# A first expert tile chosen during attention and computed beside the sort of a mixture-of-experts kernel

**Profiler page.** How to read it: one execution, slowest core, us unless ns; L and a number is a source line. 1 busy time by engine, 2 the same in 40 slices (tenths; PEclk the granted TensorE clock), 3 DMA queues, 4 the chain that set the end, 5 groups by cost and what they waited for, 6 DMA issues and landing times.

```text
span 1104.6 us, 20734 instructions
## 1 busy us (share of the span) xinstructions
PE 1059.6 (96%) x7552; PEld 925.4 (84%) x7552; DVE 553.0 (50%) x1394; ACT 379.6 (34%) x608; POOL 294.4 (27%) x348
## 2 busy tenths in 40 slices
PE   5999993999999999999999989999999999999998
PEld 4788882899999999999999978888888888888886
DVE  6577778621142211112411136676667766776665
ACT  3766641311141211122411213433343333433342
POOL 2787402264446510001101001211112121212110
PEclk8999996899999999999999999999999999999999
DMA  8877515661133111211111011111111111111110
GB/s 282 341 282 279 208 58 226 223 248 55 45 117 115 43 53 47 50 38 38 57 47 58 19 40 38 38 47 38 47 38 47 38 47 38 42 43 38 47 39 29
DMA packets 45834, 100.15 MB, mean 91 GB/s; under 512 B 15584, under 2 KB 18656, under 8 KB 45280
## 3 DMA queue, kind: packets, MB, share of 16 engines
q1 hardware_dynamic: 24832, 51.17, 12.6%
q0 software_dynamic: 9728, 28.39, 8.3%
q10 hardware_dynamic: 11232, 20.01, 4.9%
HBM read 65.80 MB, written 33.76 MB: 90 GB/s over the span
## 4 chain that ended last, share of the span: by engine, by line
PE 91%; DVE 5%; issue 2%; ACT 1%; DMA 1%; SPq 0%; POOL 0%; POOLq 0%; ACTq 0%; DVEq 0%
PE bank L996 7%; PE bank L998 7%; PE bank L997 7%; PE bank L1083 6%; PE bank L1013 6%; PE bank L1012 6%; PE bank L1017 6%; PE bank L1088 6%; PE bank L1084 6%; PE bank L1064 6%; PE bank L1060 6%; PE bank L1059 6%; PE bank L893 4%; PE bank L866 3%; PE bank L1074 3%; PE bank L876 2%
## 5 line engine op out<-in xcount | busy, mean ns | idle before, releaser
L1565 DVE SCALAR_TENSOR_TENSOR reluT_lo<-bank,reluT_hi 128x512 fp32r<-128x512 f32 x76 | 51.9, 691 | 311.8 <-ACT reluT_hi L1254 310.0
L996 PE MATMUL bank<-xT_hi,w_hi 128*128 128x256 f32 x608 | 172.1, 283 | 1.4 <-DVE xT_lo L1558 1.4
L998 PE MATMUL bank<-xT_hi,w_lo 128*128 128x256 f32 x608 | 172.1, 283 | 0.0
L997 PE MATMUL bank<-xT_lo,w_hi 128*128 128x256 f32 x608 | 172.1, 283 | 0.0
L1012 PE MATMUL bank<-w_hi,reluT_hi 128*128 128x512 f32 x304 | 120.2, 395 | 0.0
L996 PEld LDWEIGHTS bank<-xT_hi,w_hi 128*128 128x128 f32 x608 | 116.6, 192 | 2.3 <-issue 1.6
L1013 PE MATMUL bank<-w_lo,reluT_hi 128*128 128x512 f32 x304 | 118.5, 390 | 0.0
L997 PEld LDWEIGHTS bank<-xT_lo,w_hi 128*128 128x128 f32 x608 | 116.6, 192 | 0.7
L998 PEld LDWEIGHTS bank<-xT_hi,w_lo 128*128 128x128 f32 x608 | 116.7, 192 | 0.0
L1083 PE MATMUL bank<-wout_hi,hidT_hi 128*128 128x512 f32 x288 | 115.5, 401 | 1.0 <-ACT hidT_hi L1336 1.0
L1084 PE MATMUL bank<-wout_lo,hidT_hi 128*128 128x512 f32 x288 | 112.6, 391 | 0.0
(11 more groups left out here) (207 smaller groups left out, 1991.0 us busy)
## 6 DMA issues: line engine op xcount, KB each, us to landing
raw<-in_moe_w_dram SPq DMA_DIRECT2D x6, 2048.0 KB, 9.4
y_slot<-y_res ACTq DMA_DIRECT2D x38, 256.0 KB, 2.0
k_raw<-in_k_dram SPq DMA_DIRECT2D x12, 768.0 KB, 9.5
v_raw<-in_v_dram SPq DMA_DIRECT2D x12, 768.0 KB, 11.6
x_tok<-x_pair ACTq DMA_DIRECT2D x4, 2304.0 KB, 7.9
q_raw<-in_q_dram SPq DMA_DIRECT2D x6, 1152.0 KB, 10.2
y_slot<-zero_row SPq DMA_DIRECT2D x1, 3584.0 KB, 18.8
q_raw<-in_q_dram SPq DMA_DIRECT2D x6, 384.0 KB, 10.3
```

Source lines behind the costliest of these rows:

```text
L996: eng.matmul(hT_bank[g][:, f % 2, :], w1_hi[:, c, chunk], xT_hi[:, c, :], start=(c == 0), stop=False)
L997: eng.matmul(hT_bank[g][:, f % 2, :], w1_hi[:, c, chunk], xT_lo[:, c, :], start=False, stop=False)
L998: last = eng.matmul(hT_bank[g][:, f % 2, :], w1_lo[:, c, chunk], xT_hi[:, c, :], start=False, stop=(c == KD - 1))
```

**Old kernel.**

| | before |
|---|---|
| time, median of 3 | 1103.16 us (1102.95 to 1103.75) |
| profiled execution, its own time | 1106.53 us |
| span of its profile | 1104.6 us |
| TensorE busy (PE) | 1059.6 us, 96% |
| VectorE busy (DVE) | 553.0 us, 50% |
| ScalarE busy (ACT) | 379.6 us, 34% |
| GpSimd busy (POOL) | 294.4 us, 27% |
| share of the chain that ended last: PE, DVE | 91%, 5% |

**Task.**

```python
# 8 batches, 8 heads, 576 positions, head size 64; keys and values are means of 8 positions
attn = softmax((q @ k_p.T) / sqrt(64))
x = (attn @ v_p)                                   # 4608 x 512
logits = x @ w_gate + modality_bias[modality_id]   # 4608 x 8
e_idx = argmax(logits, axis=1)
gate_w = softmax(logits)[arange(N), e_idx]
out[mask] = gate_w[mask, None] * (relu(x[mask] @ w1[e]) @ w2[e])   # for each expert e, mask = (e_idx == e)
h = out @ w_in                                     # 512 x 1024
solu = h * softmax(h)
res = (layernorm(solu) * g_ln) @ w_out
```

**Change tried.** During attention, once the first two pairs (18 steps, 2304 tokens) are normalised, VectorE picks the expert that most of these tokens chose, ranks its tokens and finds the first 256 of them, in eight pieces hung on steps 22 to 29. GpSimd gathers these rows, and that expert's weights are loaded and split on GpSimd, all during attention. This tile's transposes, its high parts and its remainders are placed in the last attention step. TensorE runs its up products ahead of and between the sort's products, its high down products ahead of `slot_tokens`, and its low down products behind it; VectorE takes the remainders of its ReLU after the permutation. The sort puts the picked expert first. Tile 1 is now the first tile that needs the permutation. The copy of the pooled values moves from VectorE to ScalarE, a column product of the sort from GpSimd to VectorE, the gate's sum behind the tile list, and the tile list stands ahead of the weight step of tile 1 on VectorE. Buffers are laid out anew.

```diff
-    IDLE = (80, 20, 24)
+    IDLE = (20, 20, 24)
+    EARLY = 2 * J
+    PICK = 2 * J + LAG - 1
+    LANES_EARLY = 6
...
         @block.sync
+            eng.wait_ge(e0_ok, 1)
+            e = eng.value_load(e0_i[0:1, 0:1], min_val=0, max_val=E - 1)
+            eng.wait_ge(keys_ok, 2 * K_PARTS * PAIRS)
+            eng.dma_start(raw_up, w1_v[ds(e, 1)].squeeze(0)).then_inc(w1_in, 16)
...
         @block.gpsimd
+            eng.wait_ge(e_lane_ok, 1)
+            for c in range(LANES_EARLY, EARLY):
+                eng.tensor_scalar(e_lane_hot[:, c, :], iota_l[:, :], e_lane[:, c:c + 1], None, ALU.is_equal).then_inc(e_hots_ok, 1)
+            eng.wait_ge(w1_in, 16)
...
+                eng.tensor_copy(w1_hi[:, :, half], raw_up[:, :, half]).then_inc(w1_hi_ok[f], 1)
...
+            eng.wait_ge(e_perm_ok, 1)
...
+                eng.indirect_dma_start(out=x_rows[h][:, :], out_offset=None, in_=x_tok[0:EARLY * P, :],
+                                       in_offset=bass.IndirectOffsetOnAxis(ap=perm_e[:, h:h + 1], axis=0)).then_inc(half_in[h], 16)
...
         @block.tensor
+                if n == PICK + 2:
+                    early_totals()
+                if n == PICK + 4:
+                    early_ranks()
+                if n == PICK + 7:
+                    early_places()
...
+                if n == STEPS - 1:
+                    tile_transposed(0)
...
+                    if not later(t) and f == KF // 2 - 1:
+                        expert_counts()
...
+            up_tile(0)
+            eng.wait_ge(norm_done, STEPS)
+            for h in range(2):
+                eng.wait_ge(y_ok[h], 1)
+                down_hi(h)
+            slot_tokens()
+            for h in range(2):
+                down_lo(h)
             keep_busy(IDLE[0])
             eng.wait_ge(perm_ok, 1)
-            tile_transposed(0, IDLE[1:])
-            up_tile(0)
-            tile_transposed(1)
-            expert_tile(1)
+            tile_transposed(1, IDLE[1:])
+            up_tile(1)
+            tile_transposed(2)
...
         @block.scalar
+                if n == STEPS - 1:
+                    tile_hi(0)
...
+                if n in turn_at:
+                    copy_values(turn_at[n])
...
+            relu_hi(0, [0])
+            gate_exps()
+            relu_hi(0, range(1, KF // 2))
+            col_tokens()
+            eng.wait_ge(y_zeroed, 16)
+            y_out(1)
+            tile_hi(1)
             eng.wait_ge(tiles_ok, 2)
...
         @block.vector
-                if n in turn_at:
-                    copy_values(turn_at[n])
...
+                if n == STEPS - 1:
+                    tile_lo(0)
+                for at_step in values_at[n]:
+                    normalise(at_step)
+                if n == PICK:
+                    pick_best()
+                if n == PICK + 1:
+                    pick_onehot()
+                if n == PICK + 2:
+                    pick_expert()
+                if n == PICK + 3:
+                    pick_chosen()
+                if n == PICK + 4:
+                    pick_ranks()
+                if n == PICK + 5:
+                    pick_columns()
+                    pick_lanes(range(LANES_EARLY // 2))
+                if n == PICK + 6:
+                    pick_lanes(range(LANES_EARLY // 2, LANES_EARLY))
+                if n == PICK + 7:
+                    pick_tokens()
...
+            eng.tensor_tensor(col_hot[:, :, 1, :], col_eq, iota_cb[:, :].unsqueeze(2).broadcast_to([P, BLK, COLS]), ALU.mult)\
+               .then_inc(col_hot_ok, 1)
...
             eng.tensor_copy(perm_u[:, :], perm_b).then_inc(perm_ok, 1)
+            relu_lo(0)
...
+            tile_lo(1)
             T2 = TILES + 2
...
+            eng.wait_ge(tiles_ok, 2)
+            split_next(1, first_of(1))
```

More of the change, by code:

```diff
@@ L79, in attention_moe_solu_kernel @@
     LANES_POOL = 3
-    IDLE = (80, 20, 24)
+    IDLE = (20, 20, 24)
+    EARLY = 2 * J
+    PICK = 2 * J + LAG - 1
+    LANES_EARLY = 6
+    assert EARLY * P > E * (W - 1) and EARLY <= P
     EPS_SUM = 1e-9
@@ L187, in attention_moe_solu_kernel @@
         x_pair = at("x_pair", [P, 2, J, DM], X_AT)
+        v_lay = small("v_lay", [SP, 2, H, D])
+        k_diag = small("k_diag", [P, 2, 2, HP, 2 * SP])
+        vT = small("vT", [P, HP, SP])
+        qT = small("qT", [P, HP, P])
         v_pool = small("v_pool", [SP, 2, 2, H, VW])
[L189 to L192, removed]
         shifted = small("shifted", [P, H, SP])
@@ L211, in attention_moe_solu_kernel @@
         mod_raw = sb("mod_raw", [P, PAIRS, J, 2], I32)
-        temps = at("temps", [P, (TAIL_AT - QS_AT) // 4], QS_AT)
-        taken = [0]
+        temps = at("temps", [P, PB // 2 // 4], X_AT)
+        brief = at("brief", [P, WB // 2 // 4], V_AT + WB + WB // 2)
+        taken = [0, 0]
         def carve(n):
@@ new lines, in attention_moe_solu_kernel @@
+        column_i = carve_brief(COLS).bitcast(I32)
+        pair_i = carve_brief(COLS).bitcast(I32)
+        pair_f = carve_brief(COLS)
+        perm_a = carve_brief(COLS)
+        perm_b = carve_brief(COLS)
+        lane_hot = at("lane_hot", [P, BLK, P], D_AT + 2 * WB, BF16)[:, :, :]
+        assert DB >= 2 * WB + BLK * P * 2
+        d_next[0] = QR_AT
+        e_lane_hot = at("e_lane_hot", [P, EARLY, P], QR_AT, BF16)
+        early = at("early", [P, 1024], QR_AT + EARLY * P * 2)
+        assert EARLY * P * 2 + 4096 <= QB
@@ new lines, in attention_moe_solu_kernel, with e_carve, by_expert @@
+        e_taken = [0]
+        def e_carve(n):
+            here = e_taken[0]
+            e_taken[0] += n
+            assert e_taken[0] <= 1024
+            return early[:, here:here + n]
+        def by_expert(ap):
+            return ap.rearrange("p (c e) -> p c e", e=E)
+        e_logits = by_expert(e_carve(EARLY * E))
+        e_top = e_carve(EARLY)
+        e_cand = by_expert(e_carve(EARLY * E))
+        e_first = e_carve(EARLY)
+        e_onehot = by_expert(e_carve(EARLY * E))
+        e_count = e_carve(E // 2).bitcast(BF16)
@@ new lines, in attention_moe_solu_kernel @@
+        e_most = e_carve(1)
+        e_is = e_carve(E)
+        e_best = e_carve(1)
+        e_sel_f = e_carve(EARLY)
+        e_sel = e_carve(EARLY // 2).bitcast(BF16)
+        e_cum = e_carve(EARLY)
+        e_rank_i = e_carve(EARLY).bitcast(I32)
+        e_lane_i = e_carve(EARLY).bitcast(I32)
+        e_col_i = e_carve(EARLY).bitcast(I32)
+        e_lane = e_carve(EARLY)
+        e_col = e_carve(EARLY)
+        e_eq = e_carve(EARLY * 2).rearrange("p (c t) -> p c t", t=2)
+        e_col_hot = e_carve(EARLY * 2).bitcast(BF16).rearrange("p (c n t) -> p c n t", n=2, t=2)
@@ L302, in attention_moe_solu_kernel @@
         d_next[0] = D_AT
-        rows = at("rows", [P, DM], QR_AT + WB)
-        assert QB >= WB + DM * 4
+        rows = at("rows", [P, DM], X_AT + WB)
         hid = small("hid", [P, FF])
@@ L339, in attention_moe_solu_kernel @@
         y_zeroed = sem("y_zeroed")
+        e_asked = sem("e_asked")
+        e_summed = sem("e_summed")
+        e0_ok = sem("e0_ok")
+        e_lane_ok = sem("e_lane_ok")
+        e_hots_ok = sem("e_hots_ok")
+        e_perm_ok = sem("e_perm_ok")
+        e_w2_in = sem("e_w2_in")
         small_in = sem("small_in")
@@ L497, in attention_moe_solu_kernel @@
         xT_bank = [bank0[:, :], bank7]
[L498 removed]
+        spare = HP * SP + 2 * H * E
+        e_total_bank = bank7[:, spare:spare + E]
+        e_before_bank = bank7[:, spare + E:spare + E + EARLY]
+        e_column_bank = bank7[:, spare + E + EARLY:spare + E + 2 * EARLY]
+        e_sums_bank = bank7[:, spare + E + 2 * EARLY:spare + E + 2 * EARLY + 4]
+        assert spare + E + 2 * EARLY + 4 <= HALF
+        total = bank7[:, 0:E * BLK]
+        sums_bank = bank7[:, E * BLK:E * BLK + 2 * COLS]
+        assert E * BLK + 2 * COLS <= HALF
+        hT_bank = [b.rearrange("p (f t) -> p f t", f=2) for b in (bank3[:, :], bank4[:, :], bank12[:, 0, :], bank12[:, 1, :])]
         y_bank = [bank56[:, 0, :], bank56[:, 1, :]]
@@ L670, in _, with whole @@
[L670 to L675, removed]
+            def whole(x):
+                return x[:, :, :].rearrange("p c f -> p (c f)")
@@ new lines, in _ @@
+            eng.wait_ge(e_lane_ok, 1)
+            for c in range(LANES_EARLY, EARLY):
+                eng.tensor_scalar(e_lane_hot[:, c, :], iota_l[:, :], e_lane[:, c:c + 1], None, ALU.is_equal).then_inc(e_hots_ok, 1)
+            eng.wait_ge(w1_in, 16)
+            eng.wait_ge(b0_full, q_turn[(PAIRS - 1) * J - 1] + 1)
+            for f in range(2):
+                half = slice(f * HALF, (f + 1) * HALF)
+                eng.tensor_copy(w1_hi[:, :, half], raw_up[:, :, half]).then_inc(w1_hi_ok[f], 1)
@@ new lines, in _ @@
+            for f in range(2):
+                half = slice(f * HALF, (f + 1) * HALF)
+                eng.wait_ge(w1_hi_ok[f], 1)
+                eng.tensor_tensor(w1_lo[:, :, half], raw_up[:, :, half], w1_hi[:, :, half].bitcast(F32), ALU.subtract)\
+                   .then_inc(w1_lo_ok[f], 1)
```

(163 more changed lines are left out.)

351 lines of the change are left out of this document (194 added, 157 removed).

**Forecast.** Where the change acts, the sort's chain of small VectorE operations was taken as the bound, leaving TensorE a 34.7 us gap. The terms 16.5 - 4.5 + 2 gave 14 us: 1089 us, range 1082 to 1095.

**Outcome.** Change in run time: +0.4%.

| | before | after |
|---|---|---|
| time, median (range) | 1105.31 us (1102.95 to 1106.48) | 1109.02 us (1105.67 to 1115.15) |
| ratio after / before | | 1.004, 95% interval 1.0023 to 1.0057 |
| profiled execution, its own time | 1106.53 us | 1115.15 us |
| span of its profile | 1104.6 us | 1113.4 us |
| TensorE, VectorE busy | 1059.6, 553.0 us | 1068.5, 557.9 us |

The kernel became slower by 0.4%; a gain of 14 us was forecast. Both kernels were timed seven times here (the 1103.16 us given ahead of the prediction are a median of three). The profiled execution of after is the slowest of those timed, 6 us above the median, so its losses are some us larger than the median's.

A forecast was written before the change was run, and what follows sets the result against it.

The forecast's parts named there:

- the cost of attention: In attention, VectorE idles 15.4 us of 67; some 45 new operations, about 9 us, fit in part: loss of 4.5 us.
- The copies: In attention, four value copies of 2.17 us leave VectorE, worth perhaps 2 us.
- The sort's price: Before the permutation, from 198.67 to about 203.5: 2 us early tile's remainders, 2 us column product, 1 us new links.
- From the permutation to tile 1: After the permutation: 6 us early tile's rest, 2.5 tile 1's halves, 3 list of tiles; start near 215.
- The gain itself: One whole tile moves from the end into TensorE's 34.7 us gap; tile 1 starts near 215, not 231.5: 16.5 us.
- The strongest way to the other side: In attention and at tile 1: GpSimd's masks or splits late, TensorE stalls, gain eaten, about 1107 us; slower 0.04.

**Why the prediction was wrong.**

**Main cause.** The picked expert's weight split (casts and subtractions on 2048 columns) on GpSimd was put beside the last lane masks (one-hot comparisons on 128x128 elements) on VectorE, in the middle of attention. Three masks that take 0.6 us together took 8.25 us there, TensorE waited 8.2 us for them, and its granted clock stood at 0.50 until about 180 us. With the split held back until the early permutation (the early tile's list of rows) was there, and nothing else changed, the masks took 0.57 us, the clock stayed at 1.00, and the kernel took 1096.0 us instead of 1109.0, against 1105.3 before. Those 13 us are the difference between a slower kernel and a faster one. About 6 to 7 of them are the slow clock behind the wait, an estimate from a kernel whose spare products in the wait had the clock back at 1.00 when attention went on (1105.1 us).

**It is contention, not lateness.** With the split held back only until the masks were made, two operations on 128x2 elements took 3.54 and 4.41 us, each ending with one of GpSimd's subtractions, and the time was 1107.1 us. With the split held back until the early permutation was there, the same operations took 0.17 and 0.16 us. The Trainium skill says, in SBUF — State Buffer, section "Who interferes with whom", that VectorE and GpSimd share a pair of ports, held for the whole instruction by whichever comes first, that `tensor_scalar` and operations with two inputs in SBUF are among VectorE's that can take it, and that reductions do not. The trace agrees where something was held up: the masks and the two operations ended within 0.1 us of a GpSimd instruction, and a reduction beside GpSimd's pooling took 0.30 us. It does not show the rule for VectorE's masks beside GpSimd's masks, which took 0.60 us beside them and 0.57 us alone.

**The step that failed** is the cost of attention. The prediction counted 45 new VectorE operations, about 9 us, against VectorE's idle time, and took a loss of 4.5 us less 2 us for the value copies, 2.5 net. It priced each operation by its own length and did not ask what GpSimd would run beside it. The profiled execution fell behind by 30 us between attention steps 24 and 35 (from -1.7 to +28.3), of which some 5 to 6 us, a fall of the clock between 123 and 133 us, were in none of the other profiles. With the split held back it was 7.4 us, nearer the estimate but still 5 us above it.

**The trace of the kernel before held the sign.** In its sort one of VectorE's 33 lane masks took 3.26 us, against a median of 0.24 us, and it ended at 191.0 as GpSimd's column product did (187.77 + 3.21). The masks' group (shortest, median and longest duration in ns) and GpSimd's product:

```profile
L1533 DVE TENSOR_SCALAR lane_hot<-iota_l,temps x33: 242/243/3257, 187.6 to 195.9; 128x128 bf16<-128x128 bf16 x33
```

```profile
187.77 3.21 POOL L701 TENSOR_TENSOR temps<-temps,iota_c 128x1800 bf16<-128x1800 bf16 x1 [2.58 <-DVE temps L1530]
```

**The copies gave nothing.** They were taken as worth 2 us. Moved to ScalarE, the copy took 1.06 us there instead of 2.17 us on VectorE, but the attention step that holds it, from the scores of 23 to those of 24, took 5.82 us both before and after.

**The sort's price was too high, and hid a part of the other error.** 5 us were added to the permutation for the early tile's remainders, a column product and new links; measured, 0.2 us came on top. From the last attention step's scores to the last logits took 0.9 us more, and from there to the permutation 22.6 us instead of 23.3. The 2.0 us of the column product did come on VectorE, but with that product gone from GpSimd no mask was held up any more, and the 33 masks took 5.60 instead of 8.56 us; the gate's sum had moved away as well. With the split held back the permutation stood at 207.3; 203.5 plus the net 2.5 us of attention had been forecast. That the two are so near is luck: attention cost some 5 us more than forecast and the sort some 5 us less.

**From the permutation to tile 1** 11.5 us were taken: 6 for the rest of the early tile, 2.5 for tile 1's halves and 3 for the list of tiles. The trace has 14.8 us after, and 15.7 with the split held back; 4.1 of them are TensorE's wait at the end for VectorE, which makes the list and takes the weight step of tile 1 there. This step cost some 3 to 4 us of the gain.

**The gain itself was real.** One tile did leave the end: with the split held back tile 1 started at 223.0 instead of 231.5, and the kernel was 9.3 us faster than before. 14 us had been forecast.

**The strongest way to the other side** was told as TensorE stalling inside attention because GpSimd's masks or splits come late, at about 1107 us, with a chance of 0.04 for slower. That the stall and the time were near is in part luck, for the reason was another: GpSimd's masks were ready at 149.95, 8 us before VectorE's. What was late was VectorE, because of the split.

Left open: how much a smaller collision at the start of the pick, beside GpSimd's pooling of values, costs in the median. In the profiled execution two operations took 2.37 and 1.12 us there instead of 0.30; in the profile with the split held back they took 0.31 and 1.06 us. Whether the longer one brought the clock down at 123 us is not shown. With the pick one step later both took 0.30 us, but that kernel (1103.4 us) waited 4.2 us for GpSimd's masks instead, so it does not price it. The 5 us that attention still costs above the forecast with the split held back were not taken apart either.

**What to carry to other kernels.**

Before work is moved into another engine's idle time, look at what VectorE and GpSimd will run at the same time, and price a VectorE operation of the kind that was held up here (masks, sums and products from SBUF to SBUF) by the GpSimd instruction that may stand in its way (here 1.9 to 4.5 us for one on 2048 columns), not by its own 0.2 us. The trace of the kernel before can tell which kind that is: look for single instructions far longer than the others of their line. Where such an operation feeds the critical engine, let GpSimd's long work wait for it: one semaphore wait was worth 13 us here. Idle time on an engine is no proof that a chain fits into it. If the critical engine needs the chain's result at a fixed place in its order, each delay is paid at once, and with it the slow clock behind the wait.

**What was not expected of the hardware.**

- A tiny operation can wait as long as a larger one: 128x2 elements took 4.41 us and 128x144 took 2.37 us, against 0.16 and 0.30 us.
- Not every operation of VectorE is held up. Beside GpSimd's split, operations that read PSUM kept their 0.76 and 0.75 us, and a reciprocal from SBUF to SBUF kept its 0.20 us; beside its pooling, a reduction from SBUF to SBUF took 0.30 us.
- It goes the other way too: in the sort GpSimd's three masks took 1.99 us before, beside VectorE's masks, and 5.28 us after, beside VectorE's two operations on 128x1800 elements (2.03 us each).
- Not every pair collides: three masks on VectorE took 0.60 us beside GpSimd's masks of 0.59 us each.
- A held-up operation shows as busy and not as idle: VectorE's record has 8.25 us for masks of 0.6 us, and TensorE's waits name VectorE and not GpSimd.
- The granted clock stayed at 0.50 between 165 and 180 us although TensorE was busy for 14.11 of the 15 us. The slow stretch lasted from the end of the wait (158.2) to about 180, more than twice as long as the wait ahead of it.
